# Inverting each 64x64 system of a chunked recurrence through two 32x32 blocks, with the powers turned by VectorE

**Profile.** How to read it: one execution, slowest core, us unless ns; L and a number is a source line. 1 busy time by engine, 2 the same in 40 slices (tenths; PEclk the granted TensorE clock), 3 DMA queues, 4 the chain that set the end, 5 groups by cost and what they waited for, 6 DMA issues and landing times. The chain is left out here.

```text
span 1101.2 us, 51473 instructions
## 1 busy us (share of the span) xinstructions
PE 1005.2 (91%) x23136; PEld 729.8 (66%) x23136; DVE 580.9 (53%) x1288; ACT 435.7 (40%) x1219; POOL 323.8 (29%) x564
## 2 busy tenths in 40 slices
PE   4888877999999998999999898999999898999987
PEld 3666665667666786666766687666666787555566
DVE  6877862444346887234345787333335775210274
ACT  3766753322223565322223555422123554310165
POOL 4555553333333533123332444122322420000000
PEclk9999998999999999999999999899999998999989
DMA  7233332134122322112211231111110111000000
GB/s 241 73 109 94 110 102 80 39 94 126 48 68 61 94 62 73 32 45 65 67 42 50 86 99 54 58 41 48 41 48 24 50 57 41 21 1 1 1 13 25
DMA packets 47994, 68.38 MB, mean 62 GB/s; under 512 B 19744, under 2 KB 34848, under 8 KB 47776
## 3 DMA queue, kind: packets, MB, share of 16 engines
q1 hardware_dynamic: 47776, 65.09, 19.8%
HBM read 57.19 MB, written 7.86 MB: 59 GB/s over the span
## 5 line engine op out<-in xcount | busy, mean ns | idle before, releaser
L571 POOL TENSOR_TENSOR QI<-R,consts 128x256 f32<-128x256 f32 x180 | 135.0, 763 | 329.5 <-DVE R L793 309.5
L793 DVE COPY R<-PB 128x512 f32<-128x512 f32 (+1 forms) x147 | 95.4, 654 | 71.6 <-PE PB L1067 60.5
L666 ACT COPY R<-PB 128x512 f32<-128x512 f32 (+1 forms) x111 | 65.1, 586 | 151.8 <-PE PB L1067 145.2
L1354 PE MATMUL PB<-uf,W 128*128 128x384 f32 x320 | 112.4, 497 | 0.7 <-issue 0.7
L1386 PE MATMUL PB<-work,W 128*128 128x384 f32 x320 | 109.5, 493 | 0.0
L1059 PE MATMUL PB<-R 64*64 64x64 f32 x4032 | 85.0, 224 | 11.5 <-DVE UP L852 5.1
L1059 PEld LDWEIGHTS PB<-R 64*64 64x64 f32 x4032 | 70.7, 136 | 34.9 <-issue 22.2
L1354 PEld LDWEIGHTS PB<-uf,W 128*128 128x128 f32 x320 | 58.0, 189 | 46.3 <-issue 12.2
L1386 PEld LDWEIGHTS PB<-work,W 128*128 128x128 f32 x320 | 58.9, 190 | 37.5
L982 DVE TENSOR_SCALAR work<-PB 128x384 f32<-128x384 f32 x40 | 22.3, 558 | 115.5 <-PE PB L1361 60.2
L760 ACT COPY work<-PB 128x512 f32<-128x512 f32 (+3 forms) x128 | 53.4, 446 | 57.8 <-PE PB L1451 57.6
(11 more groups left out here) (155 smaller groups left out, 2073.1 us busy)
## 6 DMA issues: line engine op xcount, KB each, us to landing
EA<-ea_dram SPq DMA_DIRECT2D x48, 498.0 KB, 3.5
LA<-la_dram SPq DMA_DIRECT2D x48, 384.0 KB, 3.4
VT<-vt_dram SPq DMA_DIRECT2D x48, 80.0 KB, 3.0
x_mid_dram<-XO SPq DMA_DIRECT2D x192, 20.0 KB, 1.9
xs<-x_mid_dram SPq DMA_DIRECT2D x24, 160.0 KB, 3.4
out_dram<-work SPq DMA_DIRECT2D x24, 160.0 KB, 1.8
W<-w_dram SPq DMA_DIRECT2D x7, 320.0 KB, 4.4
W<-w_dram SPq DMA_DIRECT2D x1, 1280.0 KB, 8.4
```

What stands on the lines that cost most here:

```text
L571: nc.gpsimd.tensor_tensor(QI[j][:].rearrange("p (u g t) -> p u g t", u=2, g=2), src.rearrange("p u (g t) -> p u g t", g=2), eye3.unsqueeze ...
L666: freed(nc.scalar.copy(tile[:, 8 * C:8 * C + hi], ps[:, 1, 0:hi]), group, i)
L793: freed(nc.vector.tensor_copy(tile[:, lo:hi], PB[PLACE[group, i][0]][:, 0, lo:hi]), group, i)
L1354: mm = nc.tensor.matmul(b_[:, j, 0:HW], W1[:, f, lo:lo + P], uf[:, f, j * HW:(j + 1) * HW], start=(f == 0 and m % 2 == 0), stop=(f == 1 an ...
```

**Timings so far.**

| | kernel before |
|---|---|
| median of three runs | 1102.58 us |
| profiled execution | 1102.97 us, its span 1101.2 us |
| granted TensorE clock, mean | 0.977 |
| PE (TensorE matmul) busy | 1005.2 us, 91% |
| PEld (weight load) busy | 729.8 us, 66% |
| DVE (VectorE) busy | 580.9 us, 53% |
| ACT (ScalarE) busy | 435.7 us, 40% |
| POOL (GpSimd) busy | 323.8 us, 29% |
| instructions | 51473 |

**Task.**

```python
state = zeros((B, H, D, D))                      # B, H, S, D = 4, 8, 768, 40
for t in range(S):
    y[:, :, t] = einsum('bhd,bhde->bhe', rt, state)
    Sa = einsum('bhde,bhe->bhd', state, at)
    state = state * wt[:, :, None, :] - einsum('bhd,bhe->bhde', Sa, bt) + einsum('bhd,bhe->bhde', vt, kt)
x = x_in_tokens(y)                               # (4, 768, 320)
u = x + (x.transpose(0, 2, 1) @ U @ V).transpose(0, 2, 1)
x = u + relu(u @ w_ch1) @ w_ch2                  # mixing: 320 -> 1280 -> 320
x = top2_of_4_causal_attention_heads(x)          # gate, q, k, v, 768x768 scores, wo
```

**Patch.** One path for all batches. The 64x64 system is split into two diagonal 32x32 blocks and the 32x32 block below them. Q0 and the T part of UP are masked to the diagonal blocks (`low_blocks`, `upps`), the block below is kept in QO. Each of rounds r1 to r4 is one matmul per head of 96 columns (TM = 64 for the power, 32 for the sum, both blocks side by side); VectorE turns the power in 32x32 blocks while it copies it from PSUM (`flipped`), GpSimd adds the unit matrix, ScalarE copies the sum after VectorE is done (`after_vector`). r5 and r6 have 32 columns, r7 puts the inverse together with 64. The groups T42 and T31, FIRST_PERIOD, M1 and the sums on GpSimd go; period 0 to 13 all use LAST_PERIOD. A table of masks is loaded at the start.

```diff
-LAST_PERIOD = ("A3", "A1", "A2", "T42", "B2", "B3", "scan", "den", "C3", "B1", "inv", "A4", "C1", "B5", "C2", "bk", "C4")
-FIRST_PERIOD = ("B3", "A3", "scan", "B4", "den", "A1", "B1", "C2", "T42", "inv", "B2", "A2", "bk", "C4", "C3", "C1", "A4", "T31", "B5")
+LAST_PERIOD = ("A3", "A1", "A2", "B2", "B3", "scan", "den", "C3", "B1", "inv", "A4", "C1", "B5", "C2", "bk", "C4")
...
+            sp.dma_start(masks[:], t["masks"]).then_inc(masks_in, 16)
...
-            def make_qi(j, n, tile, lo):
+            def make_qi(j, n):
                 taken(pool, f"r{j}", n)
...
+                nc.gpsimd.tensor_tensor(gt(QI[j][:]), gt(QT[j][:]),
+                                        (eye if j == 1 else twice).unsqueeze(1).to_broadcast([P, 4, C]), ALU.add
                                         ).then_inc(qi_made[j], 1)
+            def make_nd(n):
+                taken(pool, "r5", n)
+                nc.gpsimd.tensor_tensor(ND..., N5..., blocks..., ALU.mult).then_inc(nd_made, 1)
-            def add_up(j, what, n, here, before):
-            def first_sum(n):
-            def make_m1(n):
...
-            def second(group, i, tile):
+            def after_vector(group, i, *whats):
+                ops = {"r1": 2, "r2": 1, "r3": 1, "r4": 1, "r5": 1, "r6": 1}
                 is_full(act, group, i)
+                partly_out(act, sum(ops[x] for x in whats if x in members_of(group, i)), group, i)
+                return PB[PLACE[group, i][0]]
+            def sums(tile, group, i, ps):
+                freed(nc.scalar.copy(by_bank(tile[:]), ps[:, :, 0:2 * TM]), group, i)
+            def put_back(i, ps):
+                freed(nc.scalar.copy(M5[:, 0:C], ps[:, 0, 2 * TM:2 * TM + C]), "B1", i)
+                for p in range(2):
+                    freed(nc.scalar.copy(M5[half(1 - p), C:2 * C], ps[half(p), 1, 2 * TM:2 * TM + C]), "B1", i)
...
-            def first(group, i, tile):
+            def flipped(j, group, i, ps):
+                freed(nc.vector.transpose(ug(QT[j]), pair(ps, 0, TM)[:, :, :, 0:C]), group, i)
...
+                freed(nc.vector.tensor_tensor(ug(at(QO, n))[:, :, :, 0:HC], pair(ps, 0, C)[:, :, :, 0:HC], below..., ALU.mult), "C2", i)
...
+                    flipped(1, "A2", n, ps)
+                    freed(nc.vector.tensor_tensor(ug(TM_[1]), pair(ps, 0, TM), less_one..., ALU.add), "A2", n)
...
+                        flipped(2, "B1", n, ps)
+                    if chunk_of("r5", n) is not None:
+                        freed(nc.vector.transpose(by_bank(N5[:]), ps[:, :, 2 * TM:2 * TM + C]), "B1", n)
...
+                        flipped(3, "C1", n, ps)
+                    if chunk_of("r6", n) is not None:
+                        freed(nc.vector.tensor_tensor(ug(EW)[:, :, :, HC:C], pair(ps, 2 * TM, HC), corner..., ALU.add), "C1", n)
...
-            def square(j, out, to, R, lo, both_=True):
-            def extend(j, out, to, M, lo):
-            def double(out, Q, R, lo):
-            def turn_back(out, bank_, R, lo):
+            def rounds(out, to, w, left, right):
+                for g, p, u in HEADS:
+                    col = to + g * w
+                    mm = nc.tensor.matmul(out[half(p ^ u), u, col:col + w], left(g, p, u), right(g, p, u), start=True,
+                                          stop=True)
                 return mm
+            def doubled(j, n, out):
+                taken(pe, f"r{j - 1}", n)
+                pe.wait_ge(qi_made[j - 1], n + 1)
+                return rounds(out, 0, TM, by_head(QI[j - 1], C), by_head(TM_[j - 1], TM))
             def round5(n, out):
...
+                return rounds(out, 2 * TM, HC, by_head(QI[4], C), by_head(M4, HC))
             def round6(n, out):
...
+                return rounds(out, 2 * TM, HC, by_head(at(QO, n), C), by_head(M5, HC))
             def round7(n, out):
...
+                return rounds(out, 2 * TM, C, by_head(ND, C), by_head(EW, C))
```

More of the change, by code:

```diff
@@ L34 @@
 LA_COLS = 12 * C
-CONSTS = P + 7 * C
+HC = C // 2
+TM = C + HC
+CONSTS = P + 5 * C
+MASK_ENDS = (0, C, 5 * C, 5 * C + TM, 6 * C + TM, 7 * C + TM, 7 * C + TM + HC, 8 * C + TM, 8 * C + TM + HC, 9 * C + TM)
 BK_DEPTH, PT_DEPTH, END_DEPTH, AF_DEPTH, VT_DEPTH, VK_DEPTH, OB_DEPTH = 5, 6, 5, 5, 4, 3, 3
@@ L60, in table @@
 def table(i):
-    return FIRST if i < NC else LAST if i <= LAST_ALONE else BESIDE
+    return LAST if i <= LAST_ALONE else BESIDE
 def chunk_of(what, i):
[L67 to L73, removed]
+    first = what in ("o2", "o3") and i <= NC + 2
+    n = i - 2 if first else i + LEAD[what]
     return n if 0 <= n < (NC if first else N) else None
 def period_of(what, n):
-    if n < NC and what in ("r1", "o2", "o3"):
-        return n - 1 if what == "r1" else n + 2
-    return n - LEAD[what]
+    return n + 2 if n < NC and what in ("o2", "o3") else n - LEAD[what]
 def members_of(group, i):
@@ L107, in recurrent_steps @@
     for i in range(-3, N + 3):
-        for what in FIRST_PERIOD if i < NC else LAST_PERIOD if i <= LAST_ALONE else PERIOD:
+        for what in LAST_PERIOD if i <= LAST_ALONE else PERIOD:
             if what == "mix" or (members_of(what, i) if what in MEMBERS else chunk_of(what, i) is not None):
@@ L306, in program @@
         ident = consts[:, 0:P]
-        eye, low, upp = (consts[:, P + j * C:P + (j + 1) * C] for j in range(3))
-        starts = consts[:, P + 3 * C:P + 7 * C]
+        eye, starts = consts[:, P:P + C], consts[:, P + C:P + 5 * C]
+        masks = sb("masks", [P, MASK_ENDS[-1]])
+        low_blocks, upps, less_one, twice, blocks, below, corner, _, _ = (
+            masks[:, lo:hi] for lo, hi in zip(MASK_ENDS, MASK_ENDS[1:]))
+        upp = upps[:, 2 * C:3 * C]
         warm = sb("warm", [P, 1])
@@ L317, in program @@
         BKf = sb("BKf", [P, 8 * C])
-        Q0, UP = sb("Q0", [P, 4 * C]), sb("UP", [P, 8 * C])
-        R1, R25, R36, R47 = sb("R1", [P, 8 * C]), sb("R25", [P, 16 * C]), sb("R36", [P, 16 * C]), sb("R47", [P, 16 * C])
+        Q0, QO, UP = sb("Q0", [P, 4 * C]), ring("QO", 2, 4 * C), sb("UP", [P, 8 * TM])
+        QT = {j: sb(f"QT{j}", [P, 4 * C]) for j in range(1, 5)}
+        QI = {j: sb(f"QI{j}", [P, 4 * C]) for j in range(1, 5)}
+        TM_ = {j: sb(f"TM{j}", [P, 4 * TM]) for j in range(1, 4)}
+        M4, M5, N5 = sb("M4", [P, 4 * HC]), sb("M5", [P, 4 * HC]), sb("N5", [P, 4 * HC])
+        ND, EW, MF = sb("ND", [P, 4 * C]), sb("EW", [P, 4 * C]), sb("MF", [P, 4 * C])
         VK = ring("VK", VK_DEPTH, TOK)
-        M1 = sb("M1", [P, 4 * C])
-        QI = {k: sb(f"QI{k}", [P, 4 * C]) for k in range(1, 6)}
         ST, SN = ring("ST", 2, 4 * C), sb("SN", [P, TOK])
@@ L374, in program @@
         den_made, inv_made = sem("den_made"), sem("inv_made")
-        bk_made, m1_made, stated = sem("bk_made"), sem("m1_made"), sem("stated")
-        qi_made = {j: sem(f"qi_made{j}") for j in range(1, 6)}
-        sum_made = {j: sem(f"sum_made{j}") for j in range(1, 7)}
+        bk_made, nd_made, stated = sem("bk_made"), sem("nd_made"), sem("stated")
+        qi_made = {j: sem(f"qi_made{j}") for j in range(1, 5)}
         stored = [sem(f"stored{j}") for j in range(2)]
@@ L411, in sent, with ug, pair @@
                     eng.wait_ge(written[j], 16 * NT * b // OB_DEPTH)
[L413 to L431, removed]
+        def ug(tile):
+            return tile[:].rearrange("p (u g t) -> p u g t", u=2, g=2)
+        def pair(ps, lo, w):
+            return ps[:, :, lo:lo + 2 * w].rearrange("p u (g t) -> p u g t", g=2)
         def gt(ap):
@@ L565, in _ @@
             pool.wait_ge(padded, 3 + BK_DEPTH)
-            eye3 = eye.unsqueeze(1)
-            def make_qi(j, n, tile, lo):
+            pool.wait_ge(masks_in, 16)
+            ones, top_ones = (masks[:, MASK_ENDS[j]:MASK_ENDS[j] + HC] for j in (7, 8))
+            nc.gpsimd.tensor_copy(UP[:].rearrange("p (u x t) -> p u x t", u=2, t=TM)[:, :, :, C:TM],
+                                  ones.unsqueeze(1).unsqueeze(1).to_broadcast([P, 2, 4, HC])).then_inc(preset, 1)
+            nc.gpsimd.tensor_copy(ug(EW)[:, :, :, 0:HC],
+                                  top_ones.unsqueeze(1).unsqueeze(1).to_broadcast([P, 2, 2, HC])).then_inc(preset, 1)
+            for tile in QO:
+                nc.gpsimd.memset(ug(tile)[:, :, :, HC:C], 0.0).then_inc(preset, 1)
+            def make_qi(j, n):
                 taken(pool, f"r{j}", n)
[L570 to L573, removed]
+                nc.gpsimd.tensor_tensor(gt(QI[j][:]), gt(QT[j][:]),
+                                        (eye if j == 1 else twice).unsqueeze(1).to_broadcast([P, 4, C]), ALU.add
                                         ).then_inc(qi_made[j], 1)
+            def make_nd(n):
+                taken(pool, "r5", n)
+                nc.gpsimd.tensor_tensor(ND[:].rearrange("p (x b t) -> p x b t", x=4, b=2),
+                                        N5[:].rearrange("p (x t) -> p x t", x=4).unsqueeze(2).to_broadcast([P, 4, 2, HC]),
```

(210 more changed lines are left out.)

128 lines of the change are left out of this document (23 added, 105 removed), and 2 rows, old and new, of the table LEAD.

**Forecast.** The prediction took TensorE to bound the kernel nearly everywhere: 1102.6 us, less 65 in batches 1 to 3, less 26 in batch 0, plus 20 lost beside attention, gives 1032 us, 80% range 1000 to 1068 us.

**Outcome.** New time over old: 1.0242, so slower.

The changed kernel takes 1131.2 us (median of four runs, 1127.16 to 1137.21) where the kernel before, on the same chip, takes 1105.0: a ratio of 1.0242, interval 1.017 to 1.0315. It is 2.4% slower, by the interval 1.7 to 3.2%. The profiled execution took 1131.77 us, its span 1130.0 us, with 8191 instructions fewer (43282 for 51473).

A forecast was written before the change was run, and what follows sets the result against it.

The forecast's parts named there:

- 26 were forecast: Batch 0, 12 chunks: 2.2 us saved a chunk from transposes, narrower products and a shorter chain, 26 us in all.
- The kernel is bound by TensorE, so matmul time taken away is time taken away.: Nearly everywhere, batch 0 alone included (PE busy 73.9 of 90 us): removed matmul time is saved unless new copies cannot keep up.
- A round's chain loses its trip through TensorE and a second copy.: Batch 0's rounds: the shorter chain was counted within the 2.2 us saved a chunk.
- 1.8 us saved in each of 36 chunks of batches 1 to 3, 65 us, less 20.: Batches 1 to 3: round matmuls fall from 4.9 to 3.1 us a chunk; some 20 us lost again beside attention.
- ScalarE's copies hold a slot about 0.5 us longer; half the saving is lost beside attention.: ScalarE waits for VectorE's turns, holding PSUM slots longer in three groups; beside attention, VectorE being busy, some 20 us is lost.
- VectorE's turns at a copy's pace.: Each chunk: four VectorE turns of 256 columns at a copy's pace plus four small operations, about 3.3 us together.
- slow turns: Attention stretches and batch 0: turns several times slower than copies, 2 us each, giving 1150 us; slower by over 1%: chance 0.05.
- Counts.: A chunk's rounds in batches 1 to 3: 56 matmuls of four instructions each before the change, 28 after.

**Why the kernel became slower, and where the prediction went wrong.**

The prediction was 1032 us (1000 to 1068): TensorE bound nearly everywhere, its saved time mostly gained. Measured: 1131.2 us, 2.4% slower than before. The step that failed first is that the kernel is bound by TensorE while batch 0 runs alone; the second is the size of the saving in batches 1 to 3.

**The main cause.** In batch 0, which runs alone, the one common path made the period 14.8 us long in place of 11.4 and the start 12.2 us later, by two waits of TensorE. One is in the order of the groups: the state update now came last in a period, so its VectorE work queued behind the three VectorE operations of the group before it (Q0, QO, UP), and TensorE, whose next group reads the state, waited 1.5 us for it. In batch 0's old order six other groups stood between the state update and the group that reads the state. The other is in the hop from one power to the next: turn by VectorE, copies by ScalarE, then the addition by GpSimd, one after the other, 3.6 us from r2's matmuls to r3's. Moving the state update alone gave 1109.97 us, letting the addition wait for the turn alone 1107.56 us, both together 1091.2 us, 1.0% faster than the kernel before, with batch 0's period at 11.6 us and its start 1.0 us earlier than before the change. That shows both waits as the cause of the slower time. It does not bring the forecast back: 1091.2 us is still 59 us above it, 20 us of it in batch 0 (its last chunk comes 6 us earlier than before the change, where 26 were forecast) and 40 us in batches 1 to 3 (5 us gained for 45).

**TensorE's clock was a consequence with a price of its own.** With batch 0 alone PE became idle about 30% of the time, and the granted clock fell from 1.00 to 0.71 between 60 and 150 us, that is, it stood at 1.2 GHz more than half of the time and at 2.4 GHz in the rest. 32 idle matmuls a period raised it to 0.91 and saved 1.3%. This fits the Trainium skill, "TensorE: Matmul & The Clock Gate", Part 1: the default state is throttled, and activity releases the throttle. Without the two waits it was 0.86, half of what had been lost; the same idle matmuls then raised it to 0.94 and cost 0.6%. With the state update moved alone the period fell by 1.7 us (14.8 to 13.1) at a clock of 0.73, so a wait costs time without the clock too. What share of the whole loss the clock made was not separated.

Point by point:

- *The kernel is bound by TensorE, so matmul time taken away is time taken away.* The step that failed for batch 0. PE was busy 73.9 of 90 us there before the change, which already left 18% in which something else ended the wait. The forecast was 26 us gained; the trace showed 40 us lost by the last chunk of batch 0 (219.8 against 179.5 us). It priced TensorE's trip that went away, but not the order of engines that came in its place, nor the change of group order.
- *A round's chain loses its trip through TensorE and a second copy.* It lost them, and gained the wait for ScalarE behind VectorE, which the prediction had put only into the holding of slots and not into the chain. Before, in the groups that hold r2 to r7, each engine copied its own PSUM bank, side by side; now both read both banks, and ScalarE waits. The Trainium skill, "PSUM — Partial Sum Buffer", section "PSUM bank collisions raise a hardware error", says that two engines may not touch one bank of the same partitions at once, reads included. The traces agree in the order of the copies; no run here shows a collision.
- *1.8 us saved in each of 36 chunks of batches 1 to 3, 65 us, less 20.* A 96-column instruction cost 35 ns for 32 and a narrow one 24 to 27 for 21, so matmul time fell by 1.6 us a chunk (126.8 us / 25 = 5.1 to 3.5). Periods beside mixing became 1.1 us shorter (22.1 to 21.0 us); those beside attention became longer (17.8 to 18.4). The whole of batches 1 to 3 with the tail gained 11.5 us (921.7 to 910.2) and not 45.
- *ScalarE's copies hold a slot about 0.5 us longer; half the saving is lost beside attention.* Mis-sized: the group of r2 and r5 was held 1.9 us after its last matmul, both in a period of batch 0 (109.15 to 111.02 us) and in one beside attention (647.19 to 649.05), where before, in batches 1 to 3, two copies ran side by side and the longer took 0.69 us. With ScalarE's copies of r2 and r3 made twice in batches 1 to 3, 0.96 us more in two groups, the kernel took 1144.52 us: the periods beside attention became 1.2 us longer and those beside mixing did not change, so the length of these copies is on the path beside attention, where the whole saving, not half, was gone. Part of it is seen in the waits of the changed kernel from 640 to 732 us (five periods). The waiting groups here read nothing of the copy named; they take over the slot that it holds:

```profile
PE PB L1045 <- ACT MF L637: 3.5, 3, 1.4
PE PB L982 <- ACT M L613: 2.1, 2, 1.4
...
PE PB L994 <- ACT TM L608: 0.8, 2, 0.5
...
PE PB L1055 <- ACT M L613: 0.5, 1, 0.5
```

They make 6.9 us, 1.4 us a period; in the kernel before, from 604 to 693 us, waits of this kind make 0.4 us in all. There are 2.2 us a period to explain: 1.6 us of matmul time saved, and a period 0.6 us longer. The clock is a further candidate (0.96 for 1.00 in these stretches), but not for all of the rest: with the addition let go early it was 1.00 from 612 to 702 us, and the period was still 18.0 us. That leaves a part of the lost saving open.
- *VectorE's turns at a copy's pace.* Right: 435 to 439 ns for 256 columns; with the small operations 3.1 us a chunk for the 3.3 forecast. The Trainium skill, "VectorE: DVE Perf Modes", section "The three transpose paths", says that VectorE turns in 32x32 blocks only, which is the block size of the change. The rival that the prediction named, slow turns, was not what happened; VectorE's busy time is the same (584.2 for 580.9 us).
- *Counts.* The prediction has 56 matmuls of four instructions in a chunk's rounds, and 28 after the change, and the note at the table of the kernel before says that a float32 matmul shows as four PE instructions. It shows as two: a round's eight matmuls, one per head, are 16 instructions in the timeline. There were 112 matmuls of two instructions, and there are 56 now. The number of instructions, 224 and 112, and with it the sum, is the same.

**What to carry to other kernels.**

Where several short chains share the engines, price a change by the hop from one matmul group to the next, engine by engine, and look at each wait of that hop: does it wait for what it reads, or for the whole group? A busy share of 82% on the engine that seems to bound a stretch does not make its saved time count; compare the period of the recurrence with the sum of its hops first. And when work is taken off TensorE, see whether what remains still keeps its clock: the idle time that is won may be paid for at half speed, as here, where the clock fell from 1.00 to 0.71.

**What the hardware showed that was not expected.**

More matmuls made the kernel faster: 32 useless matmuls in each period of batch 0 took the whole kernel from 1131.2 to 1116.94 us. In batch 0's stretch fewer PE instructions (1993 for 2660 in 90 us) went with a lower clock, so the 16 PE instructions of 96 columns of one round took 0.92 us at 111.96 us of the changed kernel (granted clock 0.50 from 111.9 to 113.3 us) and 0.56 us at 108.39 us (granted clock 1.00 from 108.3 to 109.2 us).
